# A fused kernel of convolution, gated and rational feed-forward layers: one product and two low parts moved from VectorE to GpSimd, the denominator made whole in one operation, a new order of calls

### What is the reference?

```python
w = softmax(weight, axis=-1)                       # 8 heads, 7 taps
x = causal_conv(x, w)                              # (2, 4096, 192) -> 8192 tokens x 192
gate = 1.0 / (1.0 + np.exp(-(x @ w_gate)))         # 192 -> 1536
x = (gate * (x @ w_val)) @ w_out                   # 1536 -> 192
h = x @ w_in                                       # 192 -> 2048
P = a[0] + a[1] * h + a[2] * h2 + a[3] * h3
Q = 1.0 + np.abs(b[0]) * np.abs(h) + np.abs(b[1]) * h2
return (P / (Q + 1e-06)) @ w_out2                  # 2048 -> 192
```

### What was edited?

The product of denominator and high fraction is made by GpSimd (but for the last pair), and so are the low parts of both tails (x0 and x1), with new waits where the tail buffer is written again. ScalarE's square takes the root of |b1| as its scale, so that VectorE adds the magnitude, 1 + 1e-6 and the scaled square in one operation and the product needs no addition of its own; the root is computed once, on VectorE, by a bit shift and three Newton rounds on a 128x1 tile. The last chunk's separate ScalarE pass that added the 1 is gone. The calls of all engines stand in another order.

```diff
+ROOT_ROUNDS = 3
+ROOT_STEPS = 2 + 3 * ROOT_ROUNDS
+ROOT_GUESS = 0x1FBD1DF5
...
 
                 sp.wait_ge(conv_step, (chunk + 1) * taps)
+                after(sp, x1_tail_low, chunk - 1)
                 for copy in range(2):
...
                 if count is not None:
                     act.wait_ge(numer_done, count)
                     h = pair_banks(i, w, p)
-                    nc.scalar.activation(h, h, ACT.Square).then_inc(square_done, 1)
+                    if isinstance(count, int) and count == 1:
+                        act.wait_ge(root_step, ROOT_STEPS)
+                    nc.scalar.activation(h, h, ACT.Square, scale=root_b[:]).then_inc(square_done, 1)
 
             def log(i, w, p):
                 count, j = pair_of(i, w, p)
                 if count is not None:
                     act.wait_ge(denom_done, count)
-                    nc.scalar.activation(ring(seed, j), ring(denom, j), ACT.Ln,
-                                         bias=1.0 + RATIONAL_EPS).then_inc(log_done, 1)
-
-            def raise_denominator(i, w, p):
-
-                count, j = pair_of(i, w, p)
-                act.wait_ge(denom_done, count)
-                den = ring(denom, j)
-                nc.scalar.activation(den, den, ACT.Identity, bias=1.0 + RATIONAL_EPS).then_inc(raised_done, 1)
-
-            def log_raised(i, w, p):
-                _, j = pair_of(i, w, p)
-                act.wait_ge(raised_done, whole(j // 2))
-                nc.scalar.activation(ring(seed, j), ring(denom, j), ACT.Ln).then_inc(log_done, 1)
+                    nc.scalar.activation(ring(seed, j), ring(denom, j), ACT.Ln).then_inc(log_done, 1)
 
             def log_table():
 
...
-            raise_denominator(*late(1))
-            log_raised(*late(1))
...
+            def split_x0_tail(i):
+                if is_chunk(i):
+                    pool.wait_ge(x0_tail_high, i + 1)
+                    nc.gpsimd.tensor_tensor(x0["tail_low"][:], tail_twice[:], x0["tail_high"][:].bitcast(F32),
+                                            ALU.subtract).then_inc(x0_tail_low, 1)
+
+            def split_x1_tail(i):
+                if is_chunk(i - 1):
+                    pool.wait_ge(x1_tail_high, i)
+                    nc.gpsimd.tensor_tensor(x1["tail_low"][:], tail_twice[:], x1["tail_high"][:],
+                                            ALU.subtract).then_inc(x1_tail_low, 1)
+
...
+            def product(i, w, p):
+
+                count, j = pair_of(i, w, p)
+                if count is not None:
+                    pool.wait_ge(frac_high_done, parted(count))
+                    den = ring(denom, j)
+                    nc.gpsimd.tensor_tensor(den, den, ring(frac_high, j, 2, HIGH_RING).bitcast(F32),
+                                            ALU.mult).then_inc(product_done, 1)
...
             def chunk(i):
+                product(i - 1, 2, 0)
                 split_gated(i - 1, 2, 2)
+                product(i - 1, 2, 1)
+                split_gated(i - 1, 3, 0)
                 low_fraction(i - 1, 2, 0)
+                split_gated(i - 1, 3, 1)
                 low_fraction(i - 1, 2, 1)
-                split_gated(i - 1, 3, 0)
-                split_gated(i - 1, 3, 1)
                 split_gated(i - 1, 3, 2)
                 split_x0_main(i)
+                split_x0_tail(i)
+                product(i - 1, 3, 0)
+                product(i - 1, 3, 1)
+                split_x1_tail(i)
                 low_fraction(i - 1, 3, 0)
                 low_fraction(i - 1, 3, 1)
                 split_gated(i, 0, 0)
                 split_gated(i, 0, 1)
                 split_gated(i, 0, 2)
+                product(i, 0, 0)
+                product(i, 0, 1)
                 low_fraction(i, 0, 0)
                 low_fraction(i, 0, 1)
                 split_gated(i, 1, 0)
                 split_gated(i, 1, 1)
+                product(i, 1, 0)
                 split_gated(i, 1, 2)
+                product(i, 1, 1)
                 low_fraction(i, 1, 0)
                 low_fraction(i, 1, 1)
                 split_gated(i, 2, 0)
...
             def sum_x1_tail(i):
                 if is_chunk(i - 1):
                     dve.wait_ge(x1_part_copied, i)
+                    if is_chunk(i):
+                        dve.wait_ge(x0_tail_low, i + 1)
...
                 if count is not None:
                     dve.wait_ge(square_done, count)
                     den = ring(denom, j)
-                    nc.vector.scalar_tensor_tensor(den, pair_banks(i, w, p), abs_b[:, 1:2], ring(seed, j),
-                                                   ALU.mult, ALU.add).then_inc(denom_done, 1)
+                    nc.vector.scalar_tensor_tensor(den, ring(seed, j), 1.0 + RATIONAL_EPS, pair_banks(i, w, p),
+                                                   ALU.add, ALU.add).then_inc(denom_done, 1)
...
-            def product(i, w, p):
+            def rest(i, w, p):
 
                 count, j = pair_of(i, w, p)
                 if count is not None:
-                    dve.wait_ge(frac_high_done, parted(count))
-                    den = ring(denom, j)
-                    nc.vector.scalar_tensor_tensor(den, den, 1.0 + RATIONAL_EPS,
-                                                   ring(frac_high, j, 2, HIGH_RING).bitcast(F32),
-                                                   ALU.add, ALU.mult).then_inc(product_done, 1)
-
-            def rest(i, w, p):
-
-                count, j = pair_of(i, w, p)
-                if count is not None:
-                    dve.wait_ge(product_done, parted(count))
+                    if isinstance(count, int) and count == chunks * pairs2:
+                        dve.wait_ge(last_product_done, 1)
+                    else:
+                        dve.wait_ge(product_done, parted(count))
                     den = ring(denom, j)
                     nc.vector.scalar_tensor_tensor(den, ring(numer, j), coef[:, 0:1], den,
                                                    ALU.add, ALU.subtract).then_inc(rest_done, 1)
+
+            def last_product(i, w, p):
+
+                count, j = pair_of(i, w, p)
+                dve.wait_ge(frac_high_done, parted(count))
+                den = ring(denom, j)
+                nc.vector.tensor_tensor(den, den, ring(frac_high, j, 2, HIGH_RING).bitcast(F32),
+                                        ALU.mult).then_inc(last_product_done, 1)
...
+            def root_denominator():
+
+                b = abs_b[:, 1:2]
+                dve.wait_ge(soft_act, 2)
+                nc.vector.tensor_single_scalar(root_work[:].bitcast(U32), b.bitcast(U32), 1,
+                                               ALU.logical_shift_right).then_inc(root_step, 1)
+                dve.wait_ge(root_step, 1)
+                nc.vector.tensor_single_scalar(root_b[:].bitcast(U32), root_work[:].bitcast(U32), ROOT_GUESS,
+                                               ALU.add).then_inc(root_step, 1)
+                for n in range(ROOT_ROUNDS):
+                    dve.wait_ge(root_step, 2 + 3 * n)
+                    nc.vector.reciprocal(root_work[:], root_b[:]).then_inc(root_step, 1)
+                    dve.wait_ge(root_step, 3 + 3 * n)
+                    nc.vector.scalar_tensor_tensor(root_work[:], root_work[:], b, root_b[:],
+                                                   ALU.mult, ALU.add).then_inc(root_step, 1)
+                    dve.wait_ge(root_step, 4 + 3 * n)
+                    nc.vector.tensor_scalar(root_b[:], root_work[:], 0.5, None, ALU.mult).then_inc(root_step, 1)
 
...
                 cubic(i, 0, 1)
                 denominator(i, 0, 0)
-                product(i - 1, 3, 0)
                 denominator(i, 0, 1)
+                sum_x1_tail(i)
                 rest(i - 1, 3, 0)
-                sum_x1_tail(i)
+                conv_tap(i + 1, 0)
+                gate(i, 0, 0)
                 split_x1_main(i)
-                gate(i, 0, 0)
-                split_x1_tail(i)
+                rest(i - 1, 3, 1)
                 gate(i, 0, 1)
-                product(i - 1, 3, 1)
                 gate(i, 0, 2)
-                rest(i - 1, 3, 1)
                 high_fraction(i, 0, 0)
-                conv_tap(i + 1, 0)
                 quadratic(i, 1, 0)
                 cubic(i, 1, 0)
                 quadratic(i, 1, 1)
+                cubic(i, 1, 1)
                 denominator(i, 1, 0)
-                cubic(i, 1, 1)
                 high_fraction(i, 0, 1)
                 denominator(i, 1, 1)
-                product(i, 0, 0)
+                rest(i, 0, 0)
+                high_fraction(i, 1, 0)
                 conv_tap(i + 1, 1)
-                rest(i, 0, 0)
-                product(i, 0, 1)
                 gate(i, 1, 0)
                 gate(i, 1, 1)
+                rest(i, 0, 1)
                 gate(i, 1, 2)
                 conv_tap(i + 1, 2)
-                rest(i, 0, 1)
-                conv_tap(i + 1, 3)
                 quadratic(i, 2, 0)
                 cubic(i, 2, 0)
```

(89 more changed lines are left out.)

316 lines of the change are left out of this document (151 added, 165 removed).

### Where does the old version spend its time?

The page is one execution under the profiler, slowest core; times in us unless marked ns, Lnnn a source line. Parts: engine busy times, 40 slices in busy tenths (PEclk is TensorE's granted clock), DMA queues, the critical chain, the costliest instruction groups (busy, mean ns, idle before and its releaser), DMA issues. The chain is left out here.

```text
span 1296.8 us, 16898 instructions
## 1 busy us (share of the span) xinstructions
PE 1249.4 (96%) x5452; PEld 1011.5 (78%) x5452; DVE 1240.6 (96%) x1188; ACT 1101.5 (85%) x1281; POOL 656.2 (51%) x340
## 2 busy tenths in 40 slices
PE   8989999999999999999999999999999999999888
PEld 6777788887878878888887878888888887878642
DVE  7879999999999999999999999999999999999997
ACT  6588888988988988898988988888898988989784
POOL 2525455455455546455555455545455545554442
PEclk9999999999999999999999999999999999999899
DMA  9000000000100000000000100000000000000100
GB/s 230 23 1 21 1 13 21 10 24 0 33 0 12 21 8 25 0 16 17 12 21 0 33 0 12 21 8 25 0 18 14 12 21 0 20 1 13 37 13 12
DMA packets 17592, 24.84 MB, mean 19 GB/s; under 512 B 2336, under 2 KB 11680, under 8 KB 17568
## 3 DMA queue, kind: packets, MB, share of 16 engines
q1 hardware_dynamic: 15648, 22.47, 6.2%
q10 hardware_dynamic: 1920, 2.07, 0.7%
HBM read 14.31 MB, written 6.29 MB: 16 GB/s over the span
## 5 line engine op out<-in xcount | busy, mean ns | idle before, releaser
L1180 POOL TENSOR_TENSOR frac_low<-denom,seed 128x1024 fp32r<-128x1024 f32 x121 | 357.5, 2955 | 521.0 <-DVE denom L1434 521.0
L1171 POOL TENSOR_TENSOR gated_low<-gated,gated_high 128x512 fp32r<-128x512 f32 x192 | 263.0, 1386 | 75.0 <-ACT gated_high L821 75.0
L419 PE MATMUL up_ps<-x_high,up_high 128*128 128x512 f32 x637 | 253.5, 398 | 22.4 <-DVE denom L1361 9.3
L420 PE MATMUL up_ps<-x_high,up_low 128*128 128x512 f32 x637 | 241.9, 380 | 0.0
L421 PE MATMUL up_ps<-x_low,up_high 128*128 128x512 f32 x637 | 241.9, 380 | 0.0
L422 PE MATMUL up_ps<-x_tail_high,up_tail 128*128 128x512 f32 x637 | 241.9, 380 | 0.0
L423 PE MATMUL up_ps<-x_tail_low,up_tail 128*128 128x512 f32 x637 | 241.7, 379 | 0.0
L832 ACT ACTIVATE seed<-up_ps,coef 128x1024 f32<-128x1024 f32 x128 | 142.2, 1111 | 50.3 <-POOL frac_low L1180 30.0
L419 PEld LDWEIGHTS up_ps<-x_high,up_high 128*128 128x128 f32 x637 | 120.3, 189 | 79.3 <-DVE denom L1361 41.6
L1371 DVE TENSOR_TENSOR numer<-up_ps,numer 128x1024 f32<-128x1024 f32 x128 | 156.1, 1219 | 24.2 <-ACT seed L832 18.8
L859 ACT ACTIVATE up_ps<-up_ps 128x1024 f32<-128x1024 f32 x128 | 129.3, 1010 | 56.6 <-DVE numer L1379 51.2
(11 more groups left out here) (117 smaller groups left out, 2303.1 us busy)
## 6 DMA issues: line engine op xcount, KB each, us to landing
x_raw<-x_chunks SPq DMA_DIRECT2D x16, 393.0 KB, 3.1
out_chunks<-out_main SPq DMA_DIRECT2D x16, 256.0 KB, 2.0
tail_twice<-conv SPq DMA_DIRECT2D x60, 64.0 KB, 2.0
out_chunks<-tail_part SPq DMA_DIRECT2D x16, 128.0 KB, 2.3
numer<-w_out SPq DMA_DIRECT2D x1, 1536.0 KB, 9.5
seed<-w_out ACTq DMA_DIRECT2D x1, 1152.0 KB, 13.6
denom<-w_in SPq DMA_DIRECT2D x2, 512.0 KB, 4.7
gated<-w_out SPq DMA_DIRECT2D x4, 192.0 KB, 3.0
```

What stands on the lines that cost most here:

```text
L419: nc.tensor.matmul(acc, up_high[:, cols], alternate(x["high"][:]), start=True, stop=False)
L420: nc.tensor.matmul(acc, up_low[:, cols], alternate(x["high"][:]), start=False, stop=False)
L1171: nc.gpsimd.tensor_tensor(gated_low[:, b], gated[:, b], gated_high[:, b], ALU.subtract).then_inc(gated_low_done, 1)
L1180: nc.gpsimd.tensor_tensor(ring(frac_low, j, 2, LOW_RING), ring(denom, j), ring(seed, j), ALU.mult).then_inc(frac_low_done, 1)
```

### What were the times without the change?

| | before |
|---|---|
| device time, median of 3 | 1298.38 us (1297.99 to 1298.49) |
| profiled execution: time / span | 1298.82 us / 1296.8 us |
| TensorE matmuls | 1249.4 us busy (96%), 5452 |
| VectorE | 1240.6 us (96%), 1188 |
| ScalarE | 1101.5 us (85%), 1281 |
| GpSimd | 656.2 us (51%), 340 |
| granted TensorE clock | 0.997 |

### Faster or slower?

The kernel now needs 8.9% more time.

The changed kernel takes 1413.01 us (median of 4 runs, 1411.36 to 1415.69) against 1298.43 us before (1297.99 to 1298.62): ratio 1.0885, 95% interval 1.0865 to 1.0904. It is 115 us slower, where 39 us less were forecast. Its profiled execution has a span of 1413.9 us.

A forecast was written before the change was run, and what follows sets the result against it. TensorE was to bound the steady chunks at 73.2 us, with 75 us expected instead of 77.4: 14 x 2.4 = 34 us, plus perhaps 5 us in the last chunk, so 1298 - 39 = 1259 us, range 1232 to 1288.

The forecast's parts named there:

- The step that failed: Steady chunks: no engine but TensorE is above 73.2 us, so at most 4.2 us a chunk can be won.
- the sums: Per steady chunk: VectorE loses 11.5 us, falling to about 65; GpSimd gains 26.4 us, coming to about 67.
- VectorE's sum: Steady chunk: eight products of 1.27 us and two tail low parts of about 0.68 leave VectorE; 76.1 falls to about 65.
- GpSimd's load: Steady chunk: eight multiplications of about 2.96 us and two low parts of 1.39 us raise GpSimd from 40.8 to about 67.
- TensorE's bound: Steady chunk: 340 matmuls at 0.215 us each can't go below about 73.2 us.
- the forecast of 75 us a chunk: Steady chunks: 75 us instead of 77.4, above TensorE's 73.2 because some waits on GpSimd's low parts stay.
- The rival that was named: Ring of four pairs: GpSimd's product lengthens each pair's stay, adding 48 us, 1346 us; chance of slower overall 0.09.
- the ring of four pairs: ScalarE's magnitude waits for GpSimd's low fraction; 1.7 us longer per pair, 3.4 us a chunk if all lands in both turns.
- the last chunk 5 us for six ScalarE passes: Last chunk: six ScalarE passes vanish; the last chunk gives perhaps 5 us more.

### Why was the prediction wrong?

The forecast was 1259 us (1232 to 1288); the kernel takes 1413.0 us against 1298.4 before. A rest, below, is VectorE's last operation ahead of a low fraction.

**The main cause is that VectorE and GpSimd exclude each other.** A VectorE operation with two SBUF inputs and a GpSimd operation that reads SBUF can't run at once; the later one waits for the whole of the other. Side by side in a small kernel, one of each took 3.27 us, against 2.30 and 1.14 alone. In the changed kernel VectorE is mostly the one that waits: its high fraction takes 2035 ns, its rest 1793, its convolution taps 2146, where the same calls take 1279, 1277 and 1009 ns once GpSimd reads no large tile. That is 8 x 0.756 + 8 x 0.516 + 6 x 1.137 = 17 us a chunk. TensorE feels it: it stands 90.4 us in all for VectorE's gates, the products of gate and value (before: 0.4). With GpSimd's products, low fractions and gated low parts replaced by fills of like length in the same order (their values are then left out), the kernel took 1241.97 us, so exclusion costs it 171 us, with what it does to the order of events and to TensorE's clock. The kernel before, treated alike, took 1275.46 us: 23 us of exclusion. Without exclusion the change would have won 33.5 us; the 148 us by which exclusion grew turn that into the 115 us lost. How much of the 33.5 us the new order gives and how much the moved work was not separated.

**The step that failed** is the one after the sums: VectorE falls to about 65 us a chunk, "so no engine but TensorE is then above 73.2 us". VectorE's sum took the length of its remaining operations from the kernel before and put what GpSimd's new reads do to them at nothing. There GpSimd was half idle, and of the VectorE time that ran beside its low fractions and gated low parts only 138 of 624 us were operations with two SBUF inputs. In the changed kernel 65 + 17 = 82 us; measured were 82.3 us of a chunk of 85.5. GpSimd's load came out as forecast (67 us; 65.3 measured), in part by luck: the products took 2.50 us, not 2.96, but the gated low parts grew from 1.39 to 1.63. Well forecast was TensorE's bound (73.2; 73.4 once nothing else held it).

**It could be seen in the profile before.** Of GpSimd's 121 low fractions there, 24 took 2.36 to 2.40 us. The other 97 took 2.67 to 3.37 us, and every one of them had begun while a VectorE operation with two SBUF inputs was running: each ended 2.23 to 2.26 us after that operation, as if it had started only then. I took the mean of 2.96 us for the operation's own cost. The Trainium skill, "Perfetto Trace Analysis", section "Optimizing Scalar/DVE Operations", warns that offloading between these two engines "might not help", since they share a read port; this case agrees, with 115 us.

**The shared turns, as a sum.** This is an estimate. From two small kernels that run the two engines side by side: a GpSimd multiplication of 1024 columns holds the turn 2.30 us, one of 512 1.22 us, VectorE's two-input operation of 1024 columns 3.28 - 2.30 = 0.98 us, one of 768 3.01 - 2.30 = 0.71 us; for 512 columns on VectorE I estimate 0.5 us, half of the 0.98. A chunk before: 8 x 2.30 + 13 x 1.22 + 24 x 0.98 + 6 x 0.71 + 2 x 0.5 = 63 us of 77.4. After: 16 x 2.30 + 15 x 1.22 + 16 x 0.98 + 6 x 0.71 = 75 us of 85.5. The change takes 11.5 us of VectorE's work and pays with 12 us more of the turns that both need; 75 us is above TensorE's 73.2, so the forecast of 75 us a chunk would have needed turns without a gap. Whether some other order of the same calls beats 77.4 us wasn't tried.

**The rival that was named was not the cause.** It was the ring of four pairs: ScalarE's magnitude waiting for GpSimd's low fraction of four pairs before, priced at 1346 us. That wait fell from 30.0 us to 0.3 us. The time came out on the slow side for another reason than the one given.

**The order.** The new order isn't bad in itself: without exclusion it gives 1242 us. It suits this division of work and not the old one: with the product alone put back on VectorE the kernel took 1501.5 us, with the tails back as well 1555.9. Nor did the old order save the move: with the product on GpSimd in the old order of the other engines it took 1401.6 us, though there the wait in the ring doubled to 61.1 us, so the named rival may have a part in that one. Without exclusion the new order takes 1391.0 us where VectorE keeps its old work, 116 us more than the old order's 1275.5; why was not taken apart.

**Smaller terms.** I gave the last chunk 5 us for six ScalarE passes; the whole denominator alone, in the old order, took 1299.98 us, no gain. The granted clock is 0.967 over the run (0.997 before): for 94 us in all TensorE is at 1.2 instead of 2.4 GHz (9 us before), and matmuls that start 0.216 us apart at the higher level start 0.427 us apart there. 18 of these 21 stretches begin around a gap of over 2 us between matmul starts, in which TensorE waited for VectorE, 16 times for a gate. Some 170 matmuls start in them, so I estimate at most 36 us (170 x 0.21), as a consequence of the waits and a part of the 171 us. It wasn't tested by itself; without exclusion the clock was 0.993.

No real version beat the kernel before; those under 1298 us leave work out.

### What carries over to other kernels?

Before moving elementwise work from VectorE to GpSimd, add up not only each engine's time but the time of the turns that they share: every GpSimd read of SBUF and every VectorE operation with two SBUF inputs. For 1024 columns a GpSimd multiplication holds the turn 2.30 us where VectorE's held it 0.98 us. So I would expect the move to pay while that sum stays well below the period, in an order that puts GpSimd's reads beside VectorE's work on PSUM; no run here shows such a case. Several lengths of one and the same operation in a trace, the longer ones begun beside the other engine's two-input operations, are the sign to look for; the mean hides it, and so do the waits, since the operation that stands is recorded as busy.

### What was not expected of the hardware?

- VectorE can keep GpSimd out for as long as its two-input operations follow each other: one multiplication lasted 14.61 us beside a run of twelve, and 20.28 us beside one of sixteen. If GpSimd starts first, they take turns one by one.
- A one-input scaling of 1023 columns, fast when alone (0.74 us), is excluded too (2.82 us), while the kernel's own 768-column scaling at 1.00 us is not.
- GpSimd fills of 1024 columns (0.95 us) don't disturb VectorE's two-input operations, which stay at 1.21 us beside them.
- Two operations a chunk of about 1.3 us each when nothing stands in their way, in a bad place of GpSimd's fixed queue, made the kernel 60 us slower (1359.5 against 1300.0 us). GpSimd stood 98.5 us in all before one of them; how much of the 60 us is this and how much exclusion was not separated.
